# Hash bits in eight TensorE tiles over two banks, values in five visits, and the one-hot matrix copied by ScalarE

## The edit

The bits of a head are computed by eight tiles of 64 rows by 32 columns with 192 columns of data each, where there were four tiles with 384; the results lie in two banks, alternately in one bank pair or the other. The values are visited in steps 1 to 5 with 5, 5, 5, 5 and 4 blocks, where steps 0 to 5 had 3, 4, 4, 4, 4 and 5. The fill, the bits, the one-hot rows, the codes and the copies of key rows take other steps. ScalarE instead of VectorE copies the one-hot matrix at the start, and the warm-up transposes are 26, 6, 5 and 2 instead of 22, 6, 3 and 2.

```diff
-CHUNKS = ((0, 3), (3, 7), (7, 11), (11, 15), (15, 19), (19, 24))
+CHUNKS = {1: (0, 5), 2: (5, 10), 3: (10, 15), 4: (15, 20), 5: (20, 24)}
-WARM = (22, 6, 3, 2)
+WARM = (26, 6, 5, 2)
...
# ScalarE
-                    if not last and k in (7, 10):
-                        hot_q_rows(2 * p + 2 + k // 10)
-                    if not last and k in (8, 11):
-                        hot_k_rows(2 * p + 2 + k // 11)
+                    if not first and k == 0:
+                        hot_k_rows(2 * p + 1)
+                    if not last and k in (7, 11):
+                        hot_q_rows(2 * p + 2 + k // 11)
+                    if not last and k == 8:
+                        hot_k_rows(2 * p + 2)
...
+            for hf, rows in enumerate((UP, DOWN)):
+                copy(hot[rows, hf, :, :], summed[rows, :, :]).then_inc(hot_set, 1)
             hot_q_rows(0)
...
# VectorE
-                dve.tensor_scalar(codes[n % 2][:, :], bits_bank[:, 0:HALF], 0.0, shift[:, :],
+                dve.tensor_scalar(codes[n % 2][:, :].rearrange("p (b c) -> p b c", b=2),
+                                  bits_bank[n % 2][:, :, 0:QUARTER], 0.0, shift[:, :],
                                   ALU.is_gt, ALU.subtract).then_inc(codes_done, 1)
...
-                    if k == 8 and not last:
+                    if k == 7 and not last:
                         code(2 * p + 3)
-                    if k == 10 and p + 2 < PAIRS:
+                    if k == 9 and p + 2 < PAIRS:
                         code(2 * p + 4)
...
-            dve.wait_ge(hot_set, 2)
-            for hf, rows in enumerate((UP, DOWN)):
-                dve.wait_ge(hot_zeroed, 2)
-                dve.tensor_copy(hot[rows, hf, :, :], summed[rows, :, :]).then_inc(hot_set, 1)
...
# TensorE, bits(n)
-                for hf in range(2):
-                    cols = slice(HALF * hf, HALF * hf + HALF)
-                    for side in range(2):
-                        at0 = 64 * hf + 32 * side
-                        mm = pe.matmul(bits_bank[at0:at0 + 32, 0:HALF], pr[UP, 0, 0:32], raw(n)[UP, side, cols],
-                                       start=True, stop=True)
+                for part, rows in enumerate((UP, DOWN)):
+                    for hf in range(2):
+                        at = HALF * hf + QUARTER * part
+                        for side in range(2):
+                            at0 = 64 * hf + 32 * side
+                            mm = pe.matmul(bits_bank[n % 2][at0:at0 + 32, part, 0:QUARTER],
+                                           pr[rows, 0, CODES * part:CODES * part + 32],
+                                           raw(n)[rows, side, at:at + QUARTER], start=True, stop=True)
...
# TensorE, fill_tiles(p, k) and pair(p)
-                if p == 0:
-                    return {6: (0, 1), 7: (2, 3), 10: (4, 5), 11: (6, 7)}.get(k, ())
-                return {7: (0,), 8: (1, 2), 9: (3,), 10: (4, 5), 11: (6, 7)}.get(k, ())
+                return {8: (0, 1), 9: (2, 3), 10: (4, 5), 11: (6, 7)}.get(k, ())
...
-                        if k in (6, 10):
-                            hot_rows(2 * p + 2 + k // 10)
-                        if k == 7:
+                        if k in (6, 11):
+                            hot_rows(2 * p + 2 + k // 11)
+                        if k == 6:
                             bits(2 * p + 3)
```

More of the change, by code:

```diff
@@ L225, in build @@
         hot_bank = ctx.enter_context(nc.psum_tensor("hot_bank", [128, 2, 512], F32))
-        bank = [hot_bank[:, j, :] for j in range(2)]
-        bank += [ctx.enter_context(nc.psum_tensor(f"bank{j}", [128, 512], F32))[:, :] for j in (6, 7)]
+        odd_bank = ctx.enter_context(nc.psum_tensor("odd_bank", [128, 2, 512], F32))
+        bank = [two[:, j, :] for two in (hot_bank, odd_bank) for j in range(2)]
         pair_bank = [ctx.enter_context(nc.psum_tensor(f"pair_bank{j}", [128, 2, 512], F32)) for j in range(2)]
-        bits_bank, fill_bank = bank[2], bank[3]
+        bits_bank, fill_bank = (hot_bank, odd_bank), bank[3]
+        QUARTER = HALF // 2
         mlp = [(pair_bank[0][:, 0, :], pair_bank[0][:, 1, :]), (pair_bank[1][:, 0, :], pair_bank[1][:, 1, :]),
@@ L843, in _ @@
             act.activation(q_part(0, UP, 1), raw(0)[UP, 0, :], ACT.Copy, scale=SCALE).then_inc(doubled[0], 16)
+            act.wait_ge(hot_zeroed, 2)
+            act.wait_ge(hot_set, 2)
+            for hf, rows in enumerate((UP, DOWN)):
+                copy(hot[rows, hf, :, :], summed[rows, :, :]).then_inc(hot_set, 1)
             hot_q_rows(0)
@@ L1375, in bits @@
                 at_least(pe, codes_done, n)
-                if n > 4:
-                    pe.wait_ge(x_kept, 4 * ((n - 3) // 2 - 1) + 3)
-                for hf in range(2):
-                    cols = slice(HALF * hf, HALF * hf + HALF)
-                    for side in range(2):
-                        at0 = 64 * hf + 32 * side
-                        mm = pe.matmul(bits_bank[at0:at0 + 32, 0:HALF], pr[UP, 0, 0:32], raw(n)[UP, side, cols],
-                                       start=True, stop=True)
+                if n % 2 == 1:
+                    at_least(pe, x_kept, 4 * ((n - 3) // 2))
+                elif n > 0:
+                    pe.wait_ge(hot_q_done, max(n - 1, 2))
+                    pe.wait_ge(hot_k_done, max(n - 1, 2))
+                for part, rows in enumerate((UP, DOWN)):
[6 more added lines that the diff above has]
+                                           raw(n)[rows, side, at:at + QUARTER], start=True, stop=True)
                 mm.then_inc(bits_done, 1)
@@ L1392, in hot_rows @@
                 at_least(pe, hot_k_done, n)
-                if n > 3 and n % 2 == 0:
-                    pe.wait_ge(x_kept, 4 * (n // 2 - 2) + 2)
+                if n % 2 == 0:
+                    if n > 3:
+                        pe.wait_ge(x_kept, 4 * (n // 2 - 2) + 2)
+                elif n > 1:
+                    pe.wait_ge(codes_done, min(n + 2, HEADS))
                 for hf in range(2):
@@ L1404, in fill @@
                 if kt == 0:
+                    pe.wait_ge(codes_done, min(2 * p + 4, HEADS))
                     at_least(pe, wp_kept, p)
@@ L1438, in pair @@
                             bits(2 * p + 4)
-                    if p > 0 and k < len(CHUNKS):
+                    if p > 0 and k in CHUNKS:
                         values(p - 1, *CHUNKS[k])
@@ L1446, in keep_warm @@
                 for _ in range(count):
-                    pe.transpose(fill_bank[:, 0:128], ident[:, :], ident[:, :])
+                    pe.transpose(pair_bank[1][:, 1, 0:128], ident[:, :], ident[:, :])
             def three(dst, hi, lo, m_hi, m_lo, start, stop, partial=False):
```

## The program it belongs to

```python
q_bits = (np.einsum('bhsd,dk->bhsk', q, proj) > 0).astype(np.int64)   # 6 bits
k_bits = (np.einsum('bhsd,dk->bhsk', k, proj) > 0).astype(np.int64)
mask = q_bucket[:, :, :, None] == k_bucket[:, :, None, :]
scores = scale * np.matmul(q, k.transpose(0, 1, 3, 2))
scores = np.where(mask, scores, -1000000000.0)
attn = np.exp(scores - np.max(scores, axis=-1, keepdims=True))
attn = attn / (np.sum(attn, axis=-1, keepdims=True) + 1e-09)
out = np.matmul(attn, v)
...
h = (x @ w1) * (x @ w2) @ w3            # then h @ w_out
gate = 1.0 / (1.0 + np.exp(-(x @ w_gate)))
out = (gate * (x @ w_val)) @ w_out
```

## The kernel as it stood

| what | before |
|---|---|
| time, median of 3 | 712.7 us |
| profiled execution, its time | 711.9 us |
| its span | 710.1 us |
| TensorE busy (matmul) | 690.0 us, 97% |
| VectorE busy | 405.0 us, 57% |
| ScalarE busy | 365.9 us, 52% |
| mean granted TensorE clock | 0.986 |
| bits on TensorE (L1382) | 128 instructions, median 507 ns |

### Its profile

One profiled execution on the slowest core, in us unless ns is written; L12 is line 12 of the kernel. 1 busy time (PEld: TensorE's weight loads), 2 busy tenths in 40 slices (PEclk: granted clock), 3 DMA queues, 4 the chain that ended last, 5 costly groups with the idle time before them and its releaser, 6 DMA issues.

```text
span 710.1 us, 15849 instructions
## 1 busy us (share of the span) xinstructions
PE 690.0 (97%) x6337; PEld 617.8 (87%) x6337; DVE 405.0 (57%) x642; ACT 365.9 (52%) x641; POOL 348.6 (49%) x279
## 2 busy tenths in 40 slices
PE   7799999999998999999999999999999999999998
PEld 5577777777776899999999999999999999888886
DVE  7998897888988873244173455423244254935100
ACT  4876676676686663543644347453533546505100
POOL 4696875856879876445581002355444551600000
PEclk7799999999999999999999999999999999999999
DMA  8938577676563411110000000101110002202001
GB/s 236 238 92 186 143 177 165 164 166 152 142 146 95 101 30 44 47 30 30 30 30 1 1 1 30 31 30 30 59 30 30 30 30 87 90 1 75 30 35 40
DMA packets 30285, 55.11 MB, mean 78 GB/s; under 512 B 4624, under 2 KB 18064, under 8 KB 30224
## 3 DMA queue, kind: packets, MB, share of 16 engines
q1 hardware_dynamic: 29920, 54.20, 29.0%
q10 hardware_dynamic: 304, 0.07, 0.0%
HBM read 48.30 MB, written 3.19 MB: 73 GB/s over the span
## 4 chain that ended last, share of the span: by engine, by line
PE 91%; DVE 6%; issue 2%; ACT 1%; DVEq 0%; ACTq 0%
PE pair_bank L1451 15%; PE pair_bank L1452 15%; PE pair_bank L1453 15%; PE pair_bank L1346 10%; PE hot_bank L1366 8%; PE hot_bank L1451 5%; PE hot_bank L1452 5%; PE hot_bank L1453 4%; PE bank L1410 2%; PE bank L1366 2%; PE bank L1412 2%; PE bank L1411 2%; DVE turned_p L1064 2%; PE bank L1382 2%; PE bank L1451 2%; PE bank L1452 2%
## 5 line engine op out<-in xcount | busy, mean ns | idle before, releaser
L759 ACT ACTIVATE prob<-pair_bank,least,matched 128x768 f32<-128x768 f32 x96 | 95.2, 992 | 58.8 <-DVE least L1038 46.5
L1205 DVE TENSOR_TENSOR u<-hot_bank,u 128x384 f32<-128x384 f32 x80 | 44.4, 555 | 137.7 <-ACT u L717 128.6
L717 ACT ACTIVATE u<-pair_bank 128x384 f32<-128x384 f32 x120 | 58.7, 491 | 112.4 <-PE pair_bank L1453 112.4
L1038 DVE TENSOR_REDUCE least<-pair_bank 128x1 f32<-128x770 f32 x96 | 90.4, 942 | 15.8 <-PE pair_bank L1346 15.3
L1346 PE MATMUL pair_bank<-mk,sq 128*128 128x386 f32 x384 | 91.3, 363 | 7.3 <-ACT prob L759 7.2
L1064 DVE STREAM_TRANSPOSE turned_p<-prob 128x768 f32<-128x768 f32 x96 | 92.7, 965 | 10.1 <-PE bank L1366 9.6
L1346 PEld LDWEIGHTS pair_bank<-mk,sq 128*128 128x128 f32 x384 | 68.6, 196 | 26.5 <-ACT prob L759 14.2
L1451 PE MATMUL pair_bank<-y_hi,g_hi 128*128 128x384 f32 x240 | 80.8, 337 | 0.0
L569 POOL TENSOR_TENSOR g_sum<-g_raw,g_raw 128x256 f32<-128x256 f32 x20 | 18.1, 906 | 111.6 <-PE hot_bank L1453 111.5
L582 POOL TENSOR_TENSOR g_raw_lo<-g_raw,g_hi 128x768 fp32r<-128x768 f32 x20 | 37.5, 1874 | 64.8 <-ACT g_hi L717 64.8
L1366 PE MATMUL hot_bank<-turned_p,v_rep 32*64 32x192 f32 x1152 | 56.3, 328 | 2.0 <-issue 1.0
(11 more groups left out here) (190 smaller groups left out, 1828.2 us busy)
## 6 DMA issues: line engine op xcount, KB each, us to landing
qk_raw<-in_qk SPq DMA_DIRECT2D x32, 384.0 KB, 6.8
v_rep<-in_v SPq DMA_DIRECT2D x48, 192.0 KB, 4.8
w_raw<-in_w SPq DMA_DIRECT2D x16, 256.0 KB, 4.5
inverse_all<-inverse_rows SPq DMA_DIRECT2D x16, 192.0 KB, 3.5
wo_raw<-in_wo SPq DMA_DIRECT2D x12, 256.0 KB, 3.6
out<-out_sb SPq DMA_DIRECT2D x12, 256.0 KB, 2.0
sq<-sq SPq DMA_DIRECT2D x14, 192.0 KB, 3.5
wo_raw<-in_wo SPq DMA_DIRECT2D x4, 512.0 KB, 10.3
```

The lines of the kernel that those rows point to most:

```text
L717: return act.activation(dst, src, ACT.Copy)
L759: act.activation(chunks(prob[k % 2][:, :]), scored[:, :, 0:HALF], ACT.Exp, bias=least[:, k:k + 1], scale=matched[:, k:k + 1], accum_out=ro ...
L1038: dve.tensor_reduce(least[:, k:k + 1], pair_bank[k % 2][:, :, 0:HALF + 1], AX.XY, ALU.max, negate=True).then_inc(max_done, 1)
L1205: dve.tensor_tensor(acc, src, acc, ALU.add).then_inc(done, 1)
```

## Timing with the edit

Slower: a run takes 1.6% more time than it did.

| what | before | after |
|---|---|---|
| time, median of 6 | 713.7 us (711.3 to 715.6) | 725.4 us (721.7 to 728.1) |
| ratio after to before | | 1.0162 (95% interval 1.0140 to 1.0184) |
| profiled execution: its time, its span | 711.9, 710.1 us | 721.7, 719.9 us |
| TensorE busy (matmul) | 690.0 us, 97% | 688.1 us, 96% |
| mean granted TensorE clock | 0.986 | 0.993 |

The kernel is 11.7 us slower. The profiled execution after the change is the fastest of its six, so the profiles show 9.8 of the 11.7 us. TensorE has 1.9 us less to do and waits more. The page of the kernel after, parts 1 and 4: the chain that ended last lies on TensorE for 81% of the span, where it was 91%.

The account below looks back on a forecast made before the run. TensorE was taken to bound the loop of eight head pairs from about 48 to 245 us. From 712.7 us, +7 for seven pairs and -2.5 for the start gave 717 us, range 708.5 to 721.5.

Parts of the forecast that it names:

- the mechanism of step 0: Step 1's start stays 2.0 us after step 0 began; TensorE idles about 1.3 us, three blocks (1.1 us) lose their cover.
- The first visit: First visit of the values: ScalarE's key rows, moved behind the exponential, hold it another 0.2 to 0.3 us.
- The last visit: Last visit of the values: ends some 1.2 us later, and VectorE's seventh transpose waits for it.
- Seven pairs: 7 x 1.0 = +7 us: Loop of head pairs: each of seven pairs takes 1.0 us longer, +7 us together.
- I put this half at no gain.: After the last visit: shorter bits mostly become TensorE idle in step 7, the moved fill lengthens the last three steps; no gain.
- The start: Kernel start: ScalarE's one-hot copy brings the first one-hot matmul from 11.5 to near 9.7; with shorter bits, -2 to -3 us.
- The gain itself: Bits in each pair: two heads go from 0.78 to 0.4 us each, 0.8 us less work.
- The strongest way to the other side: Last visit's 0.47 us stall falls into idle time, shorter bits count fully, 7 x 0.6 = 4 us: 707 us; faster by over 0.5%: 0.20.

Follow-up runs that it names:

- the kernel before with the new start: Kernel before with the one-hot matrix copied by ScalarE and the longer warm-up (26, 6, 5, 2), bits and visits unchanged: 711.1 us, ratio 0.9972; profiled again, 710.8 us.

## Afterwards

### Why the prediction was wrong

The prediction was 717 us, range 708.5 to 721.5; the kernel took 725.4. The main cause of the loss is the move of the values out of step 0, where TensorE waits for ScalarE anyway, into the steps that TensorE bounds: put alone into the kernel before, the five visits cost 7.2 us (720.7 against 713.5).

**The direction and the mechanism of step 0 were right.** The prediction said that the start of step 1 would stay where ScalarE's exponential puts it, that TensorE would idle about 1.3 us in step 0 (0.96 in the trace), and that the three blocks of values taken out of step 0 would stand in the open. In a pair without a stall step 0 shrank only from 2.17 to 1.83 us though its 1.1 us of blocks were gone, and steps 0 to 5 grew from 14.46 to 15.41 us. In the kernel before with five visits, moving ScalarE's copy of the filled bank behind the exponential cut step 0 from 1.96 to 1.06 us; the time fell by 1.6 us only (719.1 against 720.7), with longer stalls in its profile. The first visit was to wait another 0.2 to 0.3 us for ScalarE's key rows: step 1 took 3.06 us, and 2.71 where those rows stood elsewhere. The last visit was forecast 1.2 us later; it came 0.95 us later.

**The step that failed is the size of the loop: "Seven pairs: 7 x 1.0 = +7 us".** The loop with its end cost 14.8 us in the profiles. Two terms of that sum were put at nothing.

- *"I put this half at no gain."* This half is steps 6 to 11. They did not break even, they lost 0.74 us a pair (12.84 to 13.58), so that a pair without a stall cost 1.7 us more and not 1.0. The prediction had both effects and let them cancel: shorter bits, and a fill tile moved from step 7 to step 9. In steps 6 to 8 VectorE sets the pace, so taking out the tile (0.69 us) and 0.2 us of bits gained nothing there (5.93 us against 5.96); in step 9, where TensorE has no slack, the tile cost its full time (steps 9 to 11: 7.65 us against 6.88, step 9 alone 3.13 against 2.37). In that step the bits also have to wait for ScalarE to read the even head's key rows, because they now use the same bank; with the bits behind the fill step 9 took 2.77 us. With six visits of the values put back in the change, and the odd head's one-hot rows back in their old steps, a pair still took 28.0 us against 27.3, and the kernel 716.7 us.
- *The stalls.* TensorE stops in the visits of the values for up to 2 us without a named wait. The prediction took these stalls as they were, and let them fall into idle time only in its other outcome. They grew instead: over pairs 2 to 6 they come to 1.8 and 2.8 us in two profiles of the kernel before and to 5.3, 7.6 and 6.9 us in three of the change. That is about 4 us of the 11.7, and between 2.5 and 5.8 by the profiles compared. The kernel before with five visits had 4.4 and 4.7 us. The traces tie each stop to the arrival of an instruction packet, as told at the end; no run shows what makes them longer in the change.

The prediction also took its pair of 27.97 us from one that holds such a stall; a pair without one takes 27.3. That does not enter its sum, but a pair after the change, 28.99 us, looks only 1.0 us longer beside it.

In sum, by the first profile of either kernel: -4.8 for the start, 5 x 1.72 = +8.6 for five pairs, +3.5 for their stalls, +1.3 and +0.7 for the last two pairs, +0.8 up to the attention's output, -0.3 behind it: +9.8 us. Pair 8 took 27.8 us in the two later profiles of the change, 1.5 more than in the first. With the longer stalls of these profiles the loss comes near the 11.7 of the medians.

**The start was right in its mechanism and somewhat too small.** The forecast was -2 to -3 us. The first filled bank was copied at 42.2, 43.0 and 42.7 us in three profiles of the change, at 47.0 and 45.9 before. The one-hot copy on ScalarE is the part that shows in the time: alone it gave 711.1 us, a ratio of 0.9958, or 2.4 to 3 us. That shorter bits at a low clock add to it is not shown. The kernel before with five visits and the old start had the full granted clock (1.00) from 0 to 48 us and copied its first filled bank at 47.1 us, as late as the kernel before with 0.57 to 0.75 between 12 and 36 us. How much of the remaining 1 to 2 us comes from where stays open: the kernel before with the new start came there at 42.3 us in one profile (granted clock 1.00) and at 46.3 in another (0.77 and 0.57 between 12 and 36 us), and the change with its bits on four tiles at 46.95.

**The gain itself was overrated.** Two heads were to go from 0.78 to 0.4 us each; they went to 0.56, so 0.44 us of work a pair. Little even of that can reach the end. Halving the work of the bits in the kernel before, with nothing rearranged, made a pair 0.25 us shorter, because step 0 gave back half of what steps 6 to 11 saved; the time was 712.5 us against 712.5. In the change's own places four tiles instead of eight cost 0.3 us a pair. The change paid about 2 us a pair in order of work for 0.3 us of shorter work.

The strongest way to the other side, 707 us by the stall falling into the new idle time, did not come about: the stall stayed inside the visits. (By its own terms, 712.7 - 4 - 2.5, it was 706 us; and the stretch from 48 us on holds seven pairs, which the sum has, and not eight.)

The best kernels of the study are the kernel before with the one-hot copy on ScalarE alone, and with the longer warm-up besides (711.1 us both, ratios 0.9958 and 0.9972). The copy is the one part of the change that pays.

### What to carry to other kernels

Filler work is free only in a step whose end another engine sets. Before moving a block out of a step, look at what released that step's successor: if it is an exponential behind a copy and not TensorE, taking work out leaves a hole, and the work comes back in full in the next step that TensorE bounds. And before rearranging a loop for a shorter operation, make the operation shorter in its old place, even with part of its data left out: here that one run would have put the whole gain at 0.25 us a pair. When sizing a loop from a trace, take the pair that holds no stall, and count the stalls apart. Where an engine stops for no wait that the profile names, compare the ends of the stops with the instruction packets on the DMA queues.

### What the runs showed of the hardware

**VectorE's cast waited for GpSimd.** The two casts of the one-hot matrix (64 x 128 each) took 0.33 us and, with a start at 9.02, 1.73 us in the chain of the kernel before:

```profile
8.30 0.33 DVE hot L1174
...
9.02 1.73 DVE hot L1174
```

GpSimd was at work on keys in SBUF from 8.98 for 1.67 us, to 10.65, and the second cast ended at 10.75:

```profile
8.98 1.67 POOL L684 TENSOR_TENSOR mk<-qk_raw,mk 64x768 fp32r<-64x768 f32 x1
```

In the kernel after, ScalarE copied both in 0.64 us beside a GpSimd operation from 8.39 to 10.06. The Trainium skill, "SBUF — State Buffer", section "SBUF: two separate sides", says that a GpSimd operation and a VectorE operation in a two-port mode take one shared pair of ports under an exclusive lock, whichever starts first holding it for its whole instruction, and that ScalarE never waits on anyone there. The trace agrees: the GpSimd operation began 0.04 us ahead of the cast and ended at 10.65, the cast at 10.75, and ScalarE's copies were not held up. That the cast runs in such a mode no run here shows.

**Eight tiles with half the columns do not take half the time.** A head's bits were eight instructions of 384 columns, 0.78 us together; as sixteen of 192 columns they took 0.56 us on eight tiles and 0.85 us on four. A single instruction of 384 columns took 507 ns in the median and one of 192 columns 334 to 342, so twice the tiles gave a third less time.

**TensorE stops at fixed places, just after an instruction packet.** The stops, the stalls of the pairs, last up to 2.08 us, nearly all in the visits of the values, for nothing that the profile names. About the longest one the DMA list of the profile shows an instruction packet, here in the window from 84 to 85 us. The stop begins at 84.96, the packet runs from 84.49 to 85.75, and TensorE goes on at 87.03:

```profile
q8 instruction: 1, 0.02, 7.8%
```

In the 17 profiles of this study all 42 such stops of over 0.3 us, between 48 and 240 us, end 1.29 to 1.66 us after the end of an instruction packet; about 5% of that time lies so. They recur before the same TensorE instructions, 1004 matmuls and weight loads apart from pair to pair in the change.

The Trainium skill, "Runtime: NRT & Kernel Launch", section "Instruction fetch mechanics", says that instructions come in blocks of 16 KiB and that crossing from one to the next is mostly hidden. The packets here have that size (0.02 MB), but the traces do not bear out the second half for this loop: the stops fit a TensorE that waits for its next block, and come to 1.4 to 7.6 us over five pairs. It is not shown by experiment; no run changed the code's place in its blocks alone.
